# First network in macros of 768 tokens: seven block products where there were eight, hidden values kept in DRAM

**Profiler page.** The page is one execution under the profiler, slowest core; times in us unless marked ns, Lnnn a source line. Parts: engine busy times, 40 slices in busy tenths (PEclk is TensorE's granted clock), DMA queues, the critical chain, the costliest instruction groups (busy, mean ns, idle before and its releaser), DMA issues.

```text
span 1311.8 us, 20615 instructions
## 1 busy us (share of the span) xinstructions
PE 1292.9 (99%) x8460; PEld 1100.9 (84%) x8460; DVE 675.0 (51%) x1012; ACT 384.6 (29%) x621; POOL 68.6 (5%) x73
## 2 busy tenths in 40 slices
PE   6899999999999999999999999999999999999999
PEld 5788888888888888888888888888999999989987
DVE  4654553544544545545445445113956656666661
ACT  3533212212312313213213213114733323333330
POOL 0433000000000000000000000402000000000000
PEclk9999999999999999999999999999999999999999
DMA  9120020110110110110120100311111101101001
GB/s 368 34 73 25 32 72 24 38 66 24 56 48 24 56 48 24 56 60 12 56 72 0 56 24 0 133 64 69 37 35 44 68 24 52 68 16 60 32 17 57
DMA packets 29102, 69.65 MB, mean 53 GB/s; under 512 B 2448, under 2 KB 2448, under 8 KB 28560
## 3 DMA queue, kind: packets, MB, share of 16 engines
q1 hardware_dynamic: 24320, 59.79, 12.9%
q10 hardware_dynamic: 4752, 9.44, 1.8%
HBM read 50.35 MB, written 18.87 MB: 53 GB/s over the span
## 4 chain that ended last, share of the span: by engine, by line
PE 98%; DVE 1%; ACT 0%; DMA 0%; issue 0%; SPq 0%
PE ps L380 31%; PE ps L382 30%; PE ps L381 30%; PE ps L430 2%; PE ps L394 1%; PE ps L420 1%; PE ps L550 1%; DMA k_sb<-in_kk 0%; PE ps L462 0%; PE ps L461 0%; PE ps L476 0%; DVE row_max L813 0%; PE ps L468 0%; ACT x_next L688 0%; DVE prob_first L816 0%
## 5 line engine op out<-in xcount | busy, mean ns | idle before, releaser
L877 DVE SCALAR_TENSOR_TENSOR hl<-ps,hh 128x512 fp32r<-128x512 f32 x144 | 99.5, 691 | 328.5 <-ACT hh L634 328.5
L380 PE MATMUL ps<-xnh,w1h 128*128 128x512 f32 x576 | 228.7, 397 | 0.3 <-issue 0.3
L380 PE MATMUL ps<-hh,w2h 128*128 128x512 f32 x576 | 227.5, 395 | 0.0
L382 PE MATMUL ps<-xnh,w1l 128*128 128x512 f32 x576 | 224.7, 390 | 0.0
L382 PE MATMUL ps<-hh,w2l 128*128 128x512 f32 x576 | 224.6, 390 | 0.0
L381 PE MATMUL ps<-xnl,w1h 128*128 128x512 f32 x576 | 224.5, 390 | 0.0
L381 PE MATMUL ps<-hl,w2h 128*128 128x512 f32 x576 | 224.2, 389 | 0.0
L634 ACT ACTIVATE hh<-ps 128x512 fp32r<-128x512 f32 x144 | 85.5, 594 | 417.2 <-PE ps L382 417.2
L380 PEld LDWEIGHTS ps<-xnh,w1h 128*128 128x128 f32 x576 | 108.1, 188 | 24.3 <-DVE xnl L931 0.4
L382 PEld LDWEIGHTS ps<-hh,w2l 128*128 128x128 f32 x576 | 108.1, 188 | 23.2
L382 PEld LDWEIGHTS ps<-xnh,w1l 128*128 128x128 f32 x576 | 108.1, 188 | 22.8
(11 more groups left out here) (104 smaller groups left out, 1842.9 us busy)
## 6 DMA issues: line engine op xcount, KB each, us to landing
qv_sb<-in_qv SPq DMA_DIRECT2D x34, 512.0 KB, 3.4
x_scratch<-x_cur ACTq DMA_DIRECT2D x9, 1024.0 KB, 4.3
y_raw<-x_scratch SPq DMA_DIRECT2D x8, 1152.0 KB, 5.6
out<-o_sb SPq DMA_DIRECT2D x36, 256.0 KB, 2.0
k_sb<-in_kk SPq DMA_DIRECT2D x34, 256.0 KB, 3.5
w_raw<-in_w SPq DMA_DIRECT2D x8, 1024.0 KB, 14.8
wi_raw<-in_w_in SPq DMA_DIRECT2D x1, 2048.0 KB, 7.5
wo_raw<-in_w_out SPq DMA_DIRECT2D x1, 2048.0 KB, 8.5
```

The costliest lines, as they stand in the source:

```text
L380: nc.tensor.matmul(o, wh, xh, start=first, stop=False)
L382: return nc.tensor.matmul(o, wl, xh, start=False, stop=last)
L877: nc.vector.scalar_tensor_tensor(hl[:, f % RING, :], ps_hid(f), 0.0, hh[:, f % RING, :].bitcast(F32), ALU.max, ALU.subtract).then_inc(hl_d ...
```

**Timings so far.**

| what | value |
|---|---|
| median of three runs | 1313.93 us |
| the profiled execution, span | 1311.8 us |
| TensorE matmul busy | 1292.9 us (99%), 8460 matmuls |
| VectorE busy | 675.0 us (51%) |
| ScalarE busy | 384.6 us (29%) |
| GpSimd busy | 68.6 us (5%) |
| chain of waits that ended last | TensorE 98%, VectorE 1% |
| TensorE busy in the first 34 us | 22.08 us |
| granted TensorE clock, every 40th of the span | 9 or more tenths of full speed |
| DMA | 69.65 MB, 53 GB/s over the span |

**Reference program.**

```python
# q, k, v: (8, 8, 576, 64); nine blocks of 64 tokens, each attends to itself
scores = scale * q_c @ k_c^T;  attn = softmax(scores);  x = attn @ v_c   # -> x (8, 576, 512)

# first network
xn = (x - mean) / sqrt(var + 1e-6) * g_ln
ch = maximum(xn @ w_ch1, 0) @ w_ch2        # w_ch1 (512, 2048), w_ch2 (2048, 512)
x  = x + ch

# second network
h = maximum(x @ w_in, 0)                   # w_in (512, 1024)
conv_out = sum over 3 taps of conv_w[k] * h shifted by k - 1
out = (h * sigmoid(conv_out)) @ w_out      # w_out (1024, 512)
```

**Change tried.** The tokens go in six macros of two halves of 384 tokens (NT = 384). In a macro the first product is a 2 x 2 block product, weights by activations. It is made of seven block products P1 to P7 with sums of blocks as their operands. The sums of weight blocks (S1 to S4) are made once on GpSimd. The sums of activation blocks (T1 to T4) are made per macro on VectorE (`raw_sums`, `last_raw`), and all seven operands are split into high and low parts, the high parts on ScalarE and the low parts on VectorE (`lo_of_x`). A macro has eight units f, each with seven slots j; a slot is one product of six matmuls of 384 columns. ScalarE copies partial results between PSUM and SBUF, VectorE adds two of the four output blocks, and the relu'd or summed hidden values are stored to DRAM. In the first macro a separate pass over P1 and P2 makes the first output block, and P1 is made again in the units. After the last macro a second phase loads the hidden values, splits them and does all of the second product, half by half. The second network's computation is as before.

```diff
-NT = 512
+NM = NH // 2
+GH = NT // G2
+GM = 2 * GH
+FP = FT // 2
+KP = FT // 2
+NB = 7
+BW = 2 * P
...
+A11, A12, S4, A22, S1, S2, S3 = P1, P2, P3, P4, P5, P6, P7
+A21 = S4
+B11, B21, B22, T4, T1, T2, T3 = P1, P2, P3, P4, P5, P6, P7
+C11, C12, C21, C22 = range(4)
...
+STEADY = Plan(8, {1: 0, 9: 1, 18: 2, 25: 3, 32: 4, 41: 5}, {7: 0, 15: 1, 24: 2, 31: 3, 38: 4, 47: 5},
+              dict(hi1=12, lo1=13, mean=15, centre=16, square=17, sqsum=18, hi2=22, lo2=23, var=24, std=25, recip=29,
+                   scale=30),
+              dict(hi1=35, lo1=36, mean=38, centre=39, square=40, sqsum=41, hi2=45, lo2=46, var=47, std=48, recip=49,
+                   scale=50))
+START = Plan(6, {0: 0, 6: 1, 13: 2, 20: 3, 28: 4, 34: 5, 41: 6, 49: 7},
+             {5: 0, 11: 1, 18: 2, 26: 3, 33: 4, 39: 5, 46: 6, 55: 7},
+             dict(hi1=24, lo1=25, mean=26, centre=27, square=28, sqsum=29, hi2=33, lo2=34, var=35, std=36, recip=38,
+                  scale=39),
+             dict(hi1=44, lo1=45, mean=46, centre=47, square=48, sqsum=49, hi2=52, lo2=53, var=54, std=55, recip=55,
+                  scale=55))
...
+RAW_SUMS_AT = 52
...
+    h_dram = nc.dram_tensor("h_scratch", (P, NH * FT * NT), F32, kind="Internal").ap()
+    x_dram = nc.dram_tensor("x_scratch", (P, NH * KC * NT), F32, kind="Internal").ap()
...
+            def weight_sums(f):
+                raw = w1_raw[f][:, 1]
+                n = f * 4
+                pool.wait_ge(w1_in[f], 16)
+                nc.gpsimd.tensor_tensor(raw[:, S1, :], raw[:, A21, :], raw[:, A22, :], ALU.add).then_inc(w1_sums, 1)
+                nc.gpsimd.tensor_tensor(raw[:, S3, :], raw[:, A11, :], raw[:, A21, :], ALU.subtract).then_inc(w1_sums, 1)
+                pool.wait_ge(w1_sums, n + 1)
+                nc.gpsimd.tensor_tensor(raw[:, S2, :], raw[:, A11, :], raw[:, S1, :], ALU.subtract).then_inc(w1_sums, 1)
+                pool.wait_ge(w1_sums, n + 3)
+                nc.gpsimd.tensor_tensor(raw[:, S4, :], raw[:, A12, :], raw[:, S2, :], ALU.add).then_inc(w1_sums, 1)
+            def weight_lo(f, early):
+                at_ = slice(0, 2) if early else slice(2, NB)
+                pool.wait_ge(w1_sums, f * 4 + 4)
+                pool.wait_ge(w1h_early if early else w1h_late, f + 1)
+                nc.gpsimd.tensor_tensor(w1s[f][:, 1, at_, :], w1_raw[f][:, 1, at_, :], w1s[f][:, 0, at_, :].bitcast(F32),
+                                        ALU.subtract).then_inc(w1l_early if early else w1l_late, 1)
...
+                weight_sums(f)
+                weight_lo(f, True)
+            for f in range(3):
+                weight_lo(f, False)
...
+            def product(o, m, f, p, first, last):
+                if f == 0:
+                    pe.wait_ge(tl_done[p], m + 1)
+                for k in range(2):
+                    cols = slice(k * P, (k + 1) * P)
+                    mm = split_product(o, w1s[f][:, 0, p, cols], w1s[f][:, 1, p, cols], tt[:, p, 0, k, :], tt[:, p, 1, k, :],
+                                       first and k == 0, last and k == 1, True)
+            def first_pass(f):
+                pe.wait_ge(w1l_early, f + 1)
+                need(pe, c11_kept, f - 1)
+                o = bank(BK_A + f % 2)
+                product(o, 0, f, P1, True, False)
+                product(o, 0, f, P2, False, True).then_inc(c11_done, 1)
+            def last_product(m, f):
+                pe.wait_ge(c22_added, m * FP + f + 1)
+                for k in range(2):
+                    cols = slice(k * P, (k + 1) * P)
+                    if f == 0 and k == 0:
+                        pe.wait_ge(tl_done[P3], m + 1)
+                    mm = split_product(ps_b(f), w1s[f][:, 0, P3, cols], w1s[f][:, 1, P3, cols],
+                                       tt[:, P3, 0, k, :], tt[:, P3, 1, k, :], False, k == 1, True)
+                mm.then_inc(p3_done, 1)
+            def unit_product(m, f, j):
+                n = m * FP + f
+                if j == 0:
+                    if is_first(m):
+                        pe.wait_ge(w1l_late, f + 1)
+                        need(pe, c12_kept, n - 1)
+                        product(ps_b(f), m, f, P1, True, True).then_inc(p1_done, 1)
+                    else:
+                        pe.wait_ge(c11_kept, n)
+                        product(bank(BK_A), m, f, P1, True, True).then_inc(p1_done, 1)
+                elif j == 1:
+                    if f or not is_first(m):
+                        last_product(*((m, f - 1) if f else (m - 1, FP - 1)))
+                elif j == 2:
+                    need(pe, c21_added, n)
+                    if is_first(m) and f == 0:
+                        pe.wait_ge(c11_kept, FP)
+                    product(bank(BK_E), m, f, P7, True, True).then_inc(p7_done, 1)
+                elif j == 3:
+                    if not is_first(m):
+                        pe.wait_ge(p1_copied, n - FP + 1)
+                        product(bank(BK_A), m, f, P2, False, True).then_inc(c11_done, 1)
+                elif j == 4:
+                    product(ps_b(f), m, f, P6, False, True).then_inc(p6_done, 1)
+                elif j == 5:
+                    pe.wait_ge(p7_copied, n + 1)
+                    product(bank(BK_E), m, f, P4, False, True).then_inc(p4_done, 1)
+                else:
+                    pe.wait_ge(u2_copied, n + 1)
+                    product(ps_b(f), m, f, P5, False, True).then_inc(p5_done, 1)
+            def macro(m):
+                plan = plan_of(m)
+                for f in range(FP):
+                    for j in range(7):
+                        s = f * 7 + j
+                        if plan and s in plan.scores:
+                            i = plan.scores[s]
+                            gv = group(m, i) - 1 if values_run(m, i) else None
+                            gs = group(m, i) if scores_run(m, i) else None
+                            if gv is not None or gs is not None:
+                                values_and_scores(gv, gs)
+                        if plan and s in plan.turns and scores_run(m, plan.turns[s]):
+                            turn(group(m, plan.turns[s]))
+                        if plan:
+                            for half in plan.halves("mean", s):
+                                feature_mean(m * 2 + 2 + half, 1)
+                            for half in plan.halves("var", s):
+                                feature_mean(m * 2 + 2 + half, 2)
+                        unit_product(m, f, j)
...
+            macro(0)
+            with pe.Fori(1, NM - 2) as m:
+                macro(m)
+            macro(NM - 2)
+            macro(NM - 1)
+            last_product(NM - 1, FP - 1)
+            def down(h, slot):
+                for kp in range(KP):
+                    n = h * KP + kp
+                    pe.wait_ge(hl_done, n + 1)
+                    if kp == 0:
+                        need(pe, x2_done, (h - 1) * KC)
+                    for d in range(KC):
+                        for k in range(2):
+                            kt, cols = 2 * kp + k, slice(d * P, (d + 1) * P)
+                            mm = split_product(ps_out(slot, d), w2h[:, kt, cols], w2l[:, kt, cols],
+                                               hh[:, kp % RING, k, :], hl[:, kp % RING, k, :], kt == 0, kt == FT - 1)
+                        if kp == KP - 1:
+                            mm.then_inc(down_done, 1)
+                    if kp < KP - 1:
+                        mm.then_inc(pair_done, 1)
+            pe.wait_ge(w2l_done, 8)
+            down(0, 0)
+            pe.wait_ge(c12_kept, NM * FP)
+            down(1, 1)
+            with pe.Fori(1, NM) as mm_:
+                down(mm_ * 2, 0)
+                down(mm_ * 2 + 1, 1)
...
+            def unit_step(m, f, j):
+                n = m * FP + f
+                if j == 1 and not is_first(m):
+                    act.wait_ge(p1_done, n + 1)
+                    nc.scalar.copy(ps_b(f), bank(BK_A)).then_inc(p1_copied, 1)
+                if j == 2 and (f or not is_first(m)):
+                    keep_c12(*((m, f - 1) if f else (m - 1, FP - 1)))
+                if j == 3:
+                    act.wait_ge(p7_done, n + 1)
+                    need(act, c22_added, n)
+                    nc.scalar.copy(p7_sb[:, :], bank(BK_E)).then_inc(p7_copied, 1)
+                if j == 4 and not is_first(m):
+                    keep_c11(m, f, C11, stored_before(m, f, C11))
+                if j == 5:
+                    act.wait_ge(p6_done, n + 1)
+                    need(act, c21_added, n)
+                    nc.scalar.copy(u2_sb[:, :], ps_b(f)).then_inc(u2_copied, 1)
...
+            def hidden_hi(h, slot, kp):
+                n = h * KP + kp
+                if kp == 0:
+                    act.wait_ge(h_in_done[slot], h * 8 + 16 if slot == 0 else h * 8 + 8)
+                hidden_free(act, h, kp)
+                nc.scalar.activation(hh[:, kp % RING, :, :], h_in[slot][:, 2 * kp:2 * kp + 2, :],
```

(214 more changed lines are left out.)

1141 lines of the change are left out of this document (586 added, 555 removed).

**Predicted.** The prediction took TensorE, 99% busy, to bound the kernel. It summed 1314 - 27 (products) + 22 (four boundaries) + 8 (first boundary) + 6 (startup) + 3 (handover) = 1326 us, and said 1325, range 1301 to 1343.

**Outcome.** Change in run time: +6.5%.

The changed kernel took 1399.53 us, the median of three runs (1398.76 to 1400.2), against 1313.93 us before: a ratio of 1.0652, with a 95% interval of 1.0633 to 1.0671. It is 86 us slower; 1325 us had been forecast, with a range that ended at 1343.

A forecast was written before the change was run, and what follows sets the result against it.

The forecast's parts named there:

- a matmul of 384 columns: TensorE, product matmuls: by the line through the spacings at 512 and 288 columns, 384 columns cost 0.173 us.
- 4368 product matmuls: First network after the change: 2016 in the first product, 2304 in the second, 48 repeated by the first macro; 756.5 us.
- saving of product time: First network on TensorE: product matmuls fall from 783.5 to 756.5 us, so the seven-product form gives 27 us.
- VectorE's queue: End of each macro: VectorE's work before the add that unit 7's last product awaits takes about 14 us.
- The waits at the boundaries: Four boundaries between macros: TensorE waits some 5.5 us at each for VectorE's add, 22 us in all.
- The first boundary: First macro to second: TensorE waits about 8 us, as more of VectorE's work stands last there.
- The handover to the second product: Passage from the macros to the second phase: costs about 3 us.
- the term for the startup: Before the macros flow: preparing two halves and all weight sums costs some 6 us beyond the startup's useful products.
- The strongest way to the other side: Boundaries: VectorE's queue is shorter or absorbed by TensorE's work, giving about 1300 us; faster by over 0.2% had chance 0.22.

**Why the prediction missed.**

**What was right.** The forecast said slower. It said that a matmul of 384 columns costs 0.173 us, from the spacing at 512 and 288 columns: the traces show 0.1733. It counted 4368 product matmuls, and there are 2064 + 2304. So the saving of product time, 27 us against the kernel before, is real. It also said that VectorE, which works in strict order, would hold TensorE up wherever two macros (stretches of 768 tokens) meet, because the reciprocal, the sums of activation blocks and the low parts all stand between two adds. VectorE's queue was put at 14 us there, and it took 13.1. With the eleven VectorE passes of the block product cut to 8 columns, the kernel fell from 1399.5 to 1376.5 us and a steady macro from about 80 to 75.6.

The waits at the boundaries came close, by a path that the forecast did not have. It let TensorE wait for the add; in the trace it waits first for a copy on ScalarE, which is held up in ScalarE's strict order by copies that need VectorE's sums. Four boundaries had been put at 5.5 us each, 22 in all. Their waits are 2.95 us each and 1.6 more at the last, with 8 to 13 slow matmuls behind each, 19 us in all. The first boundary had been put at 8 us, and its wait is 9.2, by the same path. The handover to the second product had been put at 3 us, and its two waits are 2.3 and 2.4, 4.7 together.

**The steps that failed are the term for the startup, and four terms that the sum left at nothing.** A startup that now prepares two halves of tokens and all weight sums had been put at 6 us beyond its useful products. Measured: the first product that needs a sum of blocks starts at 90.6 us, with 102 product matmuls (17.7 us) done, so that 73 us were spent on other things, against 48 us before the first product of the kernel before. That is 25 us, not 6. The durations had been scaled from rows of the old first network, where GpSimd hardly works beside VectorE (60 us of 859). In this startup GpSimd works on the weights beside it, and a VectorE add of 128 columns takes 1.35 us instead of 0.28, four scalings 3.9 instead of 2.2. With GpSimd's weight work cut to 8 columns the kernel took 1382.7 us, 16.8 less, and the first product that needs a sum started at 79.6 us, 11 earlier. No engine waits for GpSimd there, so it is the slower passes that cost the time. The Trainium skill, in "SBUF — State Buffer" under "Who interferes with whom", says that a VectorE instruction with two SBUF inputs contends with a GpSimd instruction that reads SBUF; the trace agrees, as in the same stretch VectorE's subtraction from PSUM kept its 0.69 us. The other 14 of the 25 us are not GpSimd's. VectorE's block passes are 3 of them: with these cut alone, that product started at 87.3 us. With loads, block passes, GpSimd's work and attention all cut it started at 75.6 us, so 10 of the 25 stay, and no run takes them apart.

**Four terms were not in the sum at all.**

1. Attention inside the macros. A product, six matmuls of 384 columns, is 1.04 us long, where the old kernel had products of 2.7 us to hide the same softmax steps. Inside the macros TensorE waited 10.9 us for ScalarE's copy of the turned block and 10.8 for VectorE's scaling; the startup and the first boundary have the rest of the 22.4 and 16.2 us of the whole run. With those passes narrow inside the macros the kernel took 1379.8 us, 19.7 less.
2. The last macro's loads. The 3 MB of hidden values and 4 MB of w2 go ahead of the small stores in the same queue; two stores took 10.5 and 12.0 us instead of 1.8, and TensorE stood. With the loads in pieces the kernel took 1388.0 us, 11.6 less. The diff showed these loads, and the question of what lands behind them wasn't asked.
3. The second network, 417 us instead of 405. Its computation is the same, but w_out is now split on GpSimd from 995 to 1017 us, beside VectorE's passes of 576 columns, which rise there from 0.8 to between 1.2 and 1.8 us; before, it was split while the first network still ran. All but 0.5 us of the 12 are lost in the first 50 us of this stage. This is read from the traces; no run isolates it.
4. The clock. Before, the granted clock is 1.00 in every stage. After the change TensorE falls to 1.2 GHz behind the waits at every boundary of two macros, and 107 product matmuls at 0.32 us instead of 0.173 cost 15.6 us. This is no addition to the three above: the runs that took waits away took such matmuls away too. The Trainium skill, in "TensorE: Matmul & The Clock Gate" under "Part 1: The HAM clock gate", says that the engine's clock is 1.2 GHz after it has been idle. The timeline agrees: at one boundary the matmuls turn to 0.32 us apart 1.5 us after a wait of 2.96 us. In the first 55 us, before any product, the granted clock is 0.66, which cost little: with VectorE's block passes cut it was 1.00 there, and the first product came only 0.9 us earlier.

**The main cause** of the 86 us is that TensorE waits for the other engines: 113.3 us of waits against 15.6 before, and 16 us more for matmuls at half clock, against 27 us of product time saved. It isn't one wait but several that add up. Cutting VectorE's block operands gave 23.1 us, attention's passes in the macros 19.7, GpSimd's weight work 16.8 and the bursts of loads 11.6, which is 71.2 us one at a time; together they gave 66.4. The kernel with all four cuts still took 1333.2 us, since 62 us of waits stayed, among them those of the startup and of the second network. That seven products would win if all waits were gone is argued from the 27 us; no run reached it.

The strongest way to the other side had been that VectorE's queue is absorbed by TensorE's work. It wasn't, and the time was beyond the range on the slow side, since the range held only errors of the terms that were listed.

**What to carry to other kernels.**

A kernel in which the main engine is 99% busy has nearly all other work hidden; an algorithm with fewer matmuls can make that work longer and its cover shorter at once. So count the passes that every other engine gains, and set them against the new, shorter slots at each place, startup and last stage included. Follow a late result through every strictly ordered queue that it passes: here VectorE's sums reached TensorE through a copy on ScalarE. Scale a duration only from rows in which the same engines are active: 0.28 us on VectorE became 1.35 beside GpSimd. And for each bulk load that is put into a busy stretch, look for the small transfer behind it in the queue that someone needs.

**What the runs showed of the hardware.**

- VectorE's passes with both inputs in SBUF took up to 4.8 times as long beside GpSimd (0.28 to 1.35 us at 128 columns, 0.75 to 1.85 us at 576), while its reciprocal (2.55 us), with one input, and its passes from PSUM (0.69 us) kept their time. One pass with a single SBUF input did not: the addition of a constant to 8 columns rose from 0.17 to between 0.27 and 0.85 us.
- Waits of one in-order engine that had different causes added up almost fully: 71.2 us one at a time, 66.4 together.
- A wait of 3 us on TensorE costs more than 3 us: at three boundaries with a single wait of 2.95 us, 8 to 10 matmuls ran at 0.32 us instead of 0.173, another 1.2 to 1.5 us; at the boundary shown above, with 1.57 us of waiting more, it was 13 matmuls and 1.9 us.
